# Two pieces of work moved inside an activation step: the spread of the remaining values, and the transposes of queries

### What is the reference?

```python
# q, k, v: (8 batches, 8 heads, 576 tokens, 64)
k_p = k.reshape(B, H, 72, 8, D).mean(axis=3); v_p = v.reshape(B, H, 72, 8, D).mean(axis=3)
attn = softmax(q @ k_p.T / 8);  x = attn @ v_p          # 4608 tokens x 512
h = x @ w_in                                            # first layer
x2 = np.where(h > 0, h, np.exp(np.minimum(h, 0)) - 1) @ w_out
h = x2 @ w2_in                                          # second layer
out = ((a0 + a1*h + a2*h*h + a3*h*h*h) / (1 + |b0|*|h| + |b1|*h*h + 1e-6)) @ w2_out
```

### Which lines change?

GpSimd issues the two spreading multiplications of half 1 at step 10, where it issued them at step 11; in each step they follow the low-part subtraction. VectorE issues each of the three query transposes of a unit between the minimum and the join of its step (1, 4 or 14), where it issued them after the join and, at steps 1 and 4, after the transposes of probabilities. The semaphores that each operation waits on stay as they were, and so does the amount of work.

```diff
                         if not last and f == 13:
                             x_lo(b, half, 2)
                             x_lo(b, half, 3)
+                        if not last and f + 1 in SC_STEPS[1:]:
+                            q_transpose(b, half, SC_STEPS.index(f + 1))
+                        if f == 14 and 2 * b + half < NU - 2:
+                            q_transpose(b + half, 1 - half, 0)
                         elu_join(t, f)
...
                         if f - 2 in SC_STEPS:
                             prob_transpose(b, half, SC_STEPS.index(f - 2))
-                        if f + 1 in SC_STEPS[1:]:
-                            q_transpose(b, half, SC_STEPS.index(f + 1))
                         if f == 12:
                             x_lo(b, half, 0)
                             x_lo(b, half, 1)
                         if not (known and 2 * b + half == NU - 2):
-                            if f == 14:
-                                q_transpose(b + half, 1 - half, 0)
                             if f == 15:
                                 shift_scores(b + half, 1 - half, 0)
...
                     if not (known and b == PAIRS - 1):
                         if half == 0 and f == 11:
                             keys_expand(b)
-                        if half == 1 and f == 11:
+                        if half == 1 and f == 10:
                             for g in range(NR):
                                 values_expand(b, g)
```

### What did one profiled run look like?

How to read it: one execution, slowest core, us unless ns; L and a number is a source line. 1 busy time by engine, 2 the same in 40 slices (tenths; PEclk the granted TensorE clock), 3 DMA queues, 4 the chain that set the end, 5 groups by cost and what they waited for, 6 DMA issues and landing times. The chain is left out here.

```text
span 1780.3 us, 30248 instructions
## 1 busy us (share of the span) xinstructions
PE 1735.5 (97%) x10400; PEld 1570.4 (88%) x10400; DVE 1254.1 (70%) x2209; ACT 940.9 (53%) x1752; POOL 532.2 (30%) x529
## 2 busy tenths in 40 slices
PE   6899999999999999999999999999999999999998
PEld 5899999999999999999998887888888888888887
DVE  6875775667756666577636887777777777777775
ACT  3433333333333333333336777676767676767675
POOL 2332332323222323233323333222222222222222
PEclk8999999999999999999999999999999999999999
DMA  8432332323323323243134001010101010101000
GB/s 223 118 77 64 88 79 66 80 64 88 76 64 88 74 68 81 59 93 76 41 105 144 30 1 48 1 48 1 48 1 47 0 47 0 47 0 47 0 24 24
DMA packets 269605, 103.75 MB, mean 58 GB/s; under 512 B 221344, under 2 KB 245920, under 8 KB 269472
## 3 DMA queue, kind: packets, MB, share of 16 engines
q1 hardware_dynamic: 269472, 102.09, 21.9%
HBM read 69.90 MB, written 32.15 MB: 57 GB/s over the span
## 5 line engine op out<-in xcount | busy, mean ns | idle before, releaser
L1183 POOL TENSOR_TENSOR ga_lo<-g_a,ga_hi 128x288 fp32r<-128x288 f32 x256 | 214.3, 837 | 624.6 <-ACT ga_hi L712 624.6
L1192 POOL TENSOR_TENSOR gb_lo<-g_b,gb_hi 128x512 fp32r<-128x512 f32 x144 | 189.4, 1315 | 537.1 <-ACT gb_hi L755 537.1
L527 PE MATMUL hid<-xa_hi,w_hi 128*128 128x288 f32 x1024 | 307.5, 300 | 8.4 <-DVE w_lo L878 7.3
L527 PE MATMUL hid<-xa_hi,w_lo 128*128 128x288 f32 x1024 | 302.0, 295 | 0.0
L527 PE MATMUL hid<-xa_lo,w_hi 128*128 128x288 f32 x1024 | 301.6, 295 | 0.0
L706 ACT ACTIVATE e_a<-e_a 128x288 f32<-128x288 f32 x256 | 113.6, 444 | 337.5 <-DVE e_a L986 336.9
L540 PE MATMUL acc<-ga_hi,w_hi 128*128 128x288 f32 x1024 | 279.5, 295 | 0.0
L541 PE MATMUL acc<-ga_hi,w_lo 128*128 128x288 f32 x1024 | 279.2, 294 | 0.0
L577 PE MATMUL acc<-w_hi,gb_hi 128*128 128x512 f32 x576 | 229.2, 398 | 3.3 <-ACT x_sb L720 2.5
L562 PE MATMUL hid<-xb_hi,w_lo 128*128 128x512 f32 x576 | 227.6, 395 | 0.0
L562 PE MATMUL hid<-xb_hi,w_hi 128*128 128x512 f32 x576 | 227.3, 395 | 0.0
(11 more groups left out here) (122 smaller groups left out, 3336.2 us busy)
## 6 DMA issues: line engine op xcount, KB each, us to landing
p_t<-prob_t SPq DMA_DIRECT2D x135, 96.0 KB, 2.1
pt_lo<-p_t SPq DMA_DIRECT2D x45, 288.0 KB, 2.8
x_t<-x_sb SPq DMA_DIRECT2D x64, 144.0 KB, 1.9
xb_lo<-x_t SPq DMA_DIRECT2D x9, 1024.0 KB, 5.0
out<-out_sb SPq DMA_DIRECT2D x36, 256.0 KB, 2.0
q_raw<-in_q SPq DMA_DIRECT2D x240, 36.0 KB, 1.9
kv_raw<-in_k SPq DMA_DIRECT2D x32, 256.0 KB, 3.9
kv_raw<-in_v SPq DMA_DIRECT2D x64, 128.0 KB, 3.3
```

The source lines that it names most:

```text
L527: last = mm(hid[f % 2][:, 0:UN], w[:, f, c * P:(c + 1) * P], x[half][:, c, :], start=(n == 0), stop=(n == 3 * KT - 1))
L1183: nc.gpsimd.tensor_tensor(ga_lo[:, f % 2, :], g_a[:, f % 2, :], ga_hi[:, f % 2, :].bitcast(F32), ALU.subtract).then_inc(ga_lo_done, 1)
L1192: nc.gpsimd.tensor_tensor(gb_lo[f // 2 % 2][:, f % 2, :], g_b[:, f % 2, :], gb_hi[f // 2 % 2][:, f % 2, :].bitcast(F32), ALU.subtract).the ...
```

### How long did it take before?

| | before |
|---|---|
| time, median of 3 (lowest to highest) | 1780.4 us (1778.75 to 1781.22) |
| profiled execution: its own time / its span | 1782.0 us / 1780.3 us |
| granted TensorE clock, mean | 0.995 of full speed |
| TensorE matmul busy | 1735.5 us, 97% |
| VectorE busy | 1254.1 us, 70% |
| ScalarE busy | 940.9 us, 53% |
| GpSimd busy | 532.2 us, 30% |

### What was predicted before the run?

TensorE was taken to set the pace in the first stage, until about 880 us, with the second stage untouched. 1780.4 - 8.6 - 3.7 = 1768.1 us, range 1764.5 to 1773.0 us.

### Faster or slower?

The edit saved 0.95% of the run time.

The kernel with the change took 1765.03 us (median of four runs, 1762.04 to 1765.47), the kernel before 1780.81 us (1778.75 to 1781.6, four runs). The ratio is 0.9905, with a 95% interval of 0.9894 to 0.9917: 16.9 us less, between 14.8 and 18.9 us. It is faster, as forecast, but by more than the forecast 12.3 us, which lies outside that interval. The medians themselves differ by 15.8 us.

A forecast was written before the change was run, and what follows sets the result against it.

The forecast's parts named there:

- the forecast 12.3 us: First stage: total saving expected, 8.6 us of waits for expanded values plus 3.7 us of waits for transposed queries.
- could spread the values before its next subtraction without delaying that: GpSimd, step 10: expansions run from about 842.6 to near 843.8 us, before the subtraction that begins at 844.74 us.
- a transpose of 0.544 us fits the half microsecond: VectorE, behind the minimum: the transpose fills the 0.50 us idle before the exponential, costing the join under 0.1 us.
- The way to the slower side: First stage: 45 transposes each delay TensorE by 0.544 us, 24.5 us less 12.3 us saved, about 1793 us; slower 0.03.
- The margin for the values: First stage: GpSimd's expansion at step 10 would end some 3 us before TensorE asks for the values.
- take off all 8.6 us: First stage: TensorE's 7 waits for expanded remaining values, once per pair with a successor, vanish, saving 8.6 us.
- 3.7 us as well: First stage: TensorE's 5 waits for transposed queries vanish, saving 3.7 us.
- the possible gain from restarting TensorE: After TensorE's stalls: restarting may add a little more gain; no size given.

### Why was the prediction right in its direction and too small in its size?

**Main cause.** In the first stage TensorE sets the pace, and the change took away all twelve of its recurring stalls there: seven for the spread remaining values and five for transposed queries. Their waiting rows sum to 12.3 us, but by the starts of the matmuls they cost 15.2 us. Moving the spread alone took 10.3 us off the time (ratio 0.9942, 0.9925 to 0.9958), moving the transposes alone 5.7 us (0.9968, 0.9956 to 0.998), and the whole change 16.9 us (0.9905, 0.9894 to 0.9917). In the traces the first stage became 10.7, 6.0 and 16.7 us shorter. 0.5 us of the first and of the last figure are not the change's (see the sum below), and with or without them the parts simply add.

**Right: both moves do what was said.** It was argued that GpSimd, idle 2.38 us at that point, could spread the values before its next subtraction without delaying that, and that a transpose of 0.544 us fits the half microsecond that VectorE waits for the exponential. After the change both of TensorE's rows (8.6 and 3.7 us) are gone, GpSimd still idles 0.96 us ahead of that subtraction, and the joins start no later: 0.97 us behind the minimum with and without a transpose between them. The way to the slower side, in which each of 45 transposes delays TensorE by its whole length, did not occur at all. The margin for the values was overstated: some 3 us were promised between their end and TensorE's asking, but that was counted to the restart after the stall; it is 1.8 us.

**Wrong: the step "take off all 8.6 us" and "3.7 us as well".** A stall was priced at its waiting row, and the possible gain from restarting TensorE was mentioned but not put into the sum. A row counts idle time from the drawn end of the last matmul. But matmuls are drawn 0.29 us long and start every 0.13 us, so a stall also costs the 0.16 us by which the next one would have overlapped, and the second matmul after it comes 0.08 us late. Seven stalls with a row of 1.23 us cost 1.46 us each, 10.25 us and not 8.6; the five for queries 4.9 us and not 3.7. The extra is a fixed amount for each stall and not a share of it: the rows of the five, 0.60, 0.63, 0.74, 0.79 and 0.97 us, differ, and each stall gave back 0.24 us more than its row.

The Trainium skill, "Perfetto Trace Analysis", section "Tensor Engine Instruction (MATMUL, LD_WEIGHTS)", says that the reported end of a matmul is an estimate and not observed. The Trainium skill, "TensorE: Matmul & The Clock Gate", section "Step-by-step: what each phase is for", says that the drain of one matmul overlaps the fill of the next. The starts 0.13 us apart of matmuls drawn 0.29 us long are consistent with both; the 0.24 us come from the traces alone.

**Wrong: one term was left out.** In the first unit TensorE also waits for the low parts of the weights, which VectorE makes last in each step. With the transposes out of the way at steps 1 and 4 these started 0.4 us earlier (with the transposes alone moved, at 57.24 in place of 57.67 us at step 1), and TensorE with them: 0.84 us in all. The prediction rested on the waits between 85 and 880 us, and these two lie before that.

**The sum put right.** 10.25 + 4.9 + 0.84 = 16.0 us, against 16.7 us in the first stage of the two traces. Some 0.5 us of the remainder are no effect of the change. In four of the six traces TensorE's granted clock fell to half once in the first unit, for some 3 us (with the whole change from 82.0 to 85.4 us); in those four the wait of 1.54 us for weights that the kernel before has at 90.18 us is missing, and the first unit is about 0.5 us shorter than the moves in it explain. The kernel whose only edit was a spread done three times is one of the four. The last 0.2 us are not assigned. The measured median fell by 15.8 us.

**Not known beforehand: why the queries stalled only 5 times out of 45.** The reading of before did not ask. VectorE's timeline before the change, at the start of pair 6:

```profile
750.51 0.46 DVE L986 TENSOR_SCALAR e_a<-hid 128x288 f32<-128x288 f32 x1 [2.61 <-issue]
...
755.06 0.71 DVE L921 STREAM_TRANSPOSE prob_t<-prob 96x512 f32<-96x512 f32 x1
...
756.08 0.53 DVE L912 STREAM_TRANSPOSE q_t<-q_raw 128x384 f32<-128x384 f32 x1
```

TensorE, in the same kernel, restarted on these queries at

```profile
756.66 0.73 PE L486 MATMUL hid<-k,q_t 128*96 128x144 f32 x4 [0.79 <-DVE q_t L912]
```

and VectorE's timeline after the change, at the same place:

```profile
736.43 0.46 DVE L986 TENSOR_SCALAR e_a<-hid 128x288 f32<-128x288 f32 x1 [2.71 <-issue]
...
739.54 0.44 DVE L986 TENSOR_SCALAR e_a<-hid 128x288 f32<-128x288 f32 x1
739.90 0.57 DVE L912 STREAM_TRANSPOSE q_t<-q_raw 128x384 f32<-128x384 f32 x1
740.58 0.45 DVE L994 SCALAR_TENSOR_TENSOR g_a<-e_a,hid 128x288 f32<-128x288 f32 x1
```

At the start of pairs 2 to 6, and of no other, VectorE stands still for 2.4 to 2.8 us while it waits for nothing that the profile shows. These are the five times that its loop over the pairs 1 to 6 jumps back. It is late in the two steps that follow, and the transpose of step 1, last in line behind the join and the transposes of probabilities, was what TensorE then waited for. The pauses are still there after the change; the transpose now comes 3.47 us after the start of the paused step in place of 5.57 us, early enough. With the spread and that one transpose moved, and all others left behind the join, the waits were gone and the kernel took 1762.82 us (ratio 0.9898, 0.9881 to 0.9914). That the jump itself makes the pause is inferred from its place and count; it was not tried. VectorE's loop over the tiles of the second layer jumps back too, and there the trace shows no idle time that waits for nothing; a pause may hide there in waits for other engines, so the cause stays open.

### What carries over to other kernels?

Price a stall of the engine that sets the pace by the starts of its instructions on either side, not by the waiting row: here each stall cost 0.24 us more than its row, a fifth on top of short ones. When work that others wait for shares an in-order engine with work that has slack, look for the gap in which that engine waits anyway and for the earliest step at which the inputs are there. A wait that comes only in some passes points to something that happens only there, such as the turn of a loop; one early placed instruction may be all that it takes.

### What did the runs show of the hardware that was not expected?

**A longer stall costs more than its length.** In the kernel before, TensorE idled 1.23 us seven times and kept its full granted clock. Behind the last of these stalls (the third figure from the end is the granted clock):

```profile
847.00:853.00 6.00, 6.00 (x45) 6.00 (x46) 2.02 (x5) 2.05 (x6) 0.80 (x1) 1.00 0.00 0
```

With the spread done three times it idled 3.75 us, and ran at a granted clock of 0.50 (1.2 GHz) for some 3 to 6 us after each of the seven stalls. The rows grew by 17.6 us, the time by 31.0 us. By the starts of the matmuls the low clock cost 1.5 to 2.7 us behind a stall, 15.2 us behind all seven.

**The same stall can cost the clock or not.** In the first unit TensorE idles 1.8 us for the weights in all six traces (until 81.75 us in the kernel before). In four of them the granted clock fell to half within 1.5 us after that; in the other two, the kernel before and the one with the transposes alone moved, it stayed full.

**The second stage runs at one of two paces.** From first to last start of its first down matmul it took 795.5 us before, 795.6 us with the spread alone, and 795.5 us both with the transposes alone and with the spread and one transpose; but 792.2 us with the whole change and, just so, in the much slower kernel with the spread done three times. The difference is spread evenly over all its matmuls after about 1100 us, and the granted clock is the same. It does not follow the change, and it is most of the reason why the two traces differ by 20.0 us while the medians differ by 15.8 us. What chooses the pace stays open.
